# A fused attention, Fourier and token-mixing kernel: a loop over pairs of chunks in place of unrolled chunks, and another place for the split of z

### What is the reference?

```python
# weights w = softmax over the last axis of weight_gen (B, S, H=8, K=7); B, S, D = 4, 4224, 192
x1 = einsum('bshk,bskhg->bshg', w, windows of 7 tokens of x)         # attention over a window
X  = np.fft.fft(np.fft.fft(x1, axis=1), axis=2)                      # Fourier mixing
u  = x1 + np.real(X)
un = (u - mean) / np.sqrt(var + 1e-6)
x2 = u + np.maximum(un @ w_ch1, 0.0) @ w_ch2
theta = x2 @ w_theta
zr, zi = x2 * np.cos(theta), x2 * np.sin(theta)
yr = np.einsum('ts,bsd->btd', w_tok_r, zr)                           # the token mixing
yi = np.einsum('ts,bsd->btd', w_tok_i, zi)
u3 = x2 + yr + yi
return u3 + np.maximum(u3 @ w_ch, 0.0)
```

### What was edited?

Three things. In TensorE's, VectorE's and ScalarE's programs the nine unrolled chunks 1 to 9 become a loop over c2, run four times with an odd and an even chunk in its body, and chunk 9 behind it. The seven splits of z, which were beside the products 6 of pair 1 and 4, 5 and 6 of pairs 2 and 3, are now beside the products 5 of pair 1 and 1, 3 and 5 of pairs 2 and 3. And within a product the split of z now comes behind the split of the weights, on VectorE and ScalarE, where it was ahead of it; ScalarE's own wait for the product before is gone.

```diff
--- before.py
+++ after.py
@@ -360,7 +360,7 @@
         RAW_OF = {0: 0, 3: 1, 6: 3}
         SUM_OF = {1: 0, 2: 1, 4: 2, 5: 3}
 
-        ZPLACE = {1: {6: 0}, 2: {4: 1, 5: 2, 6: 3}, 3: {4: 4, 5: 5, 6: 6}}
+        ZPLACE = {1: {5: 0}, 2: {1: 1, 3: 2, 5: 3}, 3: {1: 4, 3: 5, 5: 6}}
 
         def unit(c, p, i):
 
@@ -905,14 +905,14 @@
                 r_here(c, jj, i4)
                 for i in range(STEPS):
                     add_r(c, p, i4, i)
-                    if not last and i in ZPLACE.get(i4, ()):
-                        low_z(3 * (c + 1) + jj, par, jj, ZPLACE[i4][i])
                     if last and i4 == 3 and i > 4:
                         low_left(c, i)
                     elif last and i4 == 3:
                         low_next(c, i)
                     else:
                         low_w(c, p + 1, i, (i4 + 1) % 2)
+                    if not last and i in ZPLACE.get(i4, ()):
+                        low_z(3 * (c + 1) + jj, par, jj, ZPLACE[i4][i])
 
             def low_next(c, i):
 
@@ -977,8 +977,10 @@
                 step_m(0, 0, i4, 1)
             dve.wait_ge(rl_in, 16)
             chunk(0, 0, 1)
-            for c in range(1, NG - 1):
-                chunk(c, c % 2)
+            with dve.Fori(0, (NG - 3) // 2) as c2:
+                chunk(2 * c2 + 1, 1)
+                chunk(2 * c2 + 2, 0)
+            chunk(NG - 2, 1)
 
 
             LAST = NG - 1
@@ -1360,13 +1362,12 @@
             def step_m(c, jj, i4, par):
                 last = isinstance(jj, int) and jj == 3
                 for i in range(STEPS):
-                    if not last and i in ZPLACE.get(i4, ()):
-                        act.wait_ge(mm_done, mixed(c, pair(jj, i4), i - 1))
-                        high_z(3 * (c + 1) + jj, par, jj, ZPLACE[i4][i])
                     if last and i4 == 3 and i > 4:
                         left_w(c, i)
                     else:
                         next_w(c, jj, i4, i)
+                    if not last and i in ZPLACE.get(i4, ()):
+                        high_z(3 * (c + 1) + jj, par, jj, ZPLACE[i4][i])
 
             def left_m(c):
                 for i in (5, 6):
@@ -1415,8 +1416,10 @@
             for i4 in range(2, 4):
                 step_m(0, 0, i4, 1)
             chunk(0, 0, 1)
-            for c in range(1, NG - 1):
-                chunk(c, c % 2)
+            with act.Fori(0, (NG - 3) // 2) as c2:
+                chunk(2 * c2 + 1, 1)
+                chunk(2 * c2 + 2, 0)
+            chunk(NG - 2, 1)
 
 
             LAST = NG - 1
@@ -1720,8 +1723,10 @@
             for i4 in range(1, 4):
                 step_m(0, 0, i4, 0)
             chunk(0, 0, 1)
-            for c in range(1, NG - 1):
-                chunk(c, c % 2)
+            with pe.Fori(0, (NG - 3) // 2) as c2:
+                chunk(2 * c2 + 1, 1)
+                chunk(2 * c2 + 2, 0)
+            chunk(NG - 2, 1)
 
 
             LAST = NG - 1
```

### Where does the old version spend its time?

One profiled execution on the slowest core, in us unless ns is written; L12 is line 12 of the kernel. 1 busy time (PEld: TensorE's weight loads), 2 busy tenths in 40 slices (PEclk: granted clock), 3 DMA queues, 4 the chain that ended last, 5 costly groups with the idle time before them and its releaser, 6 DMA issues.

```text
span 3148.5 us, 57324 instructions
## 1 busy us (share of the span) xinstructions
PE 3039.9 (97%) x17542; PEld 2873.3 (91%) x17542; DVE 2445.8 (78%) x4263; ACT 1323.5 (42%) x2474; POOL 1635.5 (52%) x1536
## 2 busy tenths in 40 slices
PE   6888889999999899999999999999999999999999
PEld 4666469989898899999999999999999999999999
DVE  8887667777778787878878787887878787887776
ACT  2222346666666443433334333433433343333443
POOL 7897026766667554545445453545545454543221
PEclk9999999999999999999999999999999999999999
DMA  7775742332333666666666565665656666565442
GB/s 246 272 279 194 263 148 101 113 115 101 116 111 121 218 228 218 237 216 226 228 219 233 204 241 208 229 237 212 234 205 238 217 231 224 221 230 172 133 150 65
DMA packets 213450, 618.45 MB, mean 196 GB/s; under 512 B 20288, under 2 KB 61504, under 8 KB 211200
## 3 DMA queue, kind: packets, MB, share of 16 engines
q1 hardware_dynamic: 203600, 603.19, 53.9%
q10 hardware_dynamic: 9696, 13.37, 1.5%
HBM read 399.82 MB, written 216.66 MB: 196 GB/s over the span
## 4 chain that ended last, share of the span: by engine, by line
PE 84%; POOLq 6%; DVE 3%; issue 2%; DMA 1%; POOL 1%; SPq 1%; ACT 1%; DVEq 0%; ACTq 0%
PE banks L1657 63%; PE banks L1485 11%; POOLq L1078 6%; PE banks L1595 4%; PE banks L1597 3%; PE banks L1581 2%; POOL head L1076 1%; PE banks L1734 1%; DMA m_scr<-mst 1%; DVE zl L835 0%; DVE hl L810 0%; SPq L467 0%; PE banks L1571 0%; DVE wl L830 0%; PE banks L1573 0%
## 5 line engine op out<-in xcount | busy, mean ns | idle before, releaser
L1657 PE MATMUL banks<-zh,wh 128*128 128x384 f32 x3828 | 1286.9, 336 | 13.3 <-DVE rbuf L887 13.3
L1657 PE MATMUL banks<-zh,wl 128*128 128x384 f32 x3828 | 1280.7, 335 | 0.0
L1657 PE MATMUL banks<-zl,wh 128*128 128x384 f32 x3828 | 1280.5, 334 | 0.0
L887 DVE TENSOR_TENSOR rbuf<-rbuf,banks 128x384 f32<-128x384 f32 x1168 | 646.2, 553 | 312.1 <-PE banks L1657 274.2
L1657 PEld LDWEIGHTS banks<-zh,wh 128*128 128x128 f32 x3828 | 719.9, 188 | 14.5 <-DVE wl L830 7.3
L1657 PEld LDWEIGHTS banks<-zl,wh 128*128 128x128 f32 x3828 | 719.9, 188 | 0.0
L1657 PEld LDWEIGHTS banks<-zh,wl 128*128 128x128 f32 x3828 | 719.5, 188 | 0.0
L1111 POOL TENSOR_TENSOR wsum<-wraw 128x384 f32<-128x384 f32 x176 | 179.6, 1021 | 1021.0 <-DVE wl L830 895.8
L1302 ACT ACTIVATE wh<-wsum 128x384 fp32r<-128x384 f32 x704 | 370.8, 527 | 722.9 <-PE banks L1657 701.5
L1302 ACT ACTIVATE wh<-wraw 128x384 fp32r<-128x384 f32 x528 | 278.5, 528 | 492.8 <-PE banks L1657 492.8
L830 DVE TENSOR_TENSOR wl<-wsum,wh 128x384 fp32r<-128x384 f32 x664 | 446.0, 672 | 34.3 <-ACT wh L1302 5.1
(11 more groups left out here) (147 smaller groups left out, 4276.7 us busy)
## 6 DMA issues: line engine op xcount, KB each, us to landing
wraw<-w_pairs SPq DMA_DIRECT2D x176, 768.0 KB, 6.7
rbuf<-y_scr SPq DMA_DIRECT2D x176, 768.0 KB, 5.7
y_scr<-rbuf SPq DMA_DIRECT2D x160, 768.0 KB, 4.0
xin<-x_pad SPq DMA_DIRECT2D x22, 1728.0 KB, 8.1
z_scr<-zsc SPq DMA_DIRECT2D x33, 768.0 KB, 4.1
zraw<-z_scr SPq DMA_DIRECT2D x33, 768.0 KB, 7.2
x_scr<-x1s SPq DMA_DIRECT2D x22, 576.0 KB, 3.0
t_scr<-tst ACTq DMA_DIRECT2D x44, 288.0 KB, 4.3
```

The source lines that it names most:

```text
L887: dve.tensor_tensor(part, part, dst(k, i), ALU.add).then_inc(r_done, 1)
L1657: last = pe.matmul(dst, l[w][:, q, :], r[par][:, operand, q, :], start=starts and q == 0 and t == 0, stop=q == 2 and t == 2, skip_group_ch ...
```

### What were the times without the change?

| what | value |
|---|---|
| median of 3 runs | 3150.78 us (3150.33 to 3151.44) |
| the profiled execution | 3150.33 us, span 3148.5 us, mean granted clock 0.989 |
| TensorE busy | 3039.9 us (97%) |
| VectorE busy | 2445.8 us (78%) |
| ScalarE busy | 1323.5 us (42%) |
| GpSimd busy | 1635.5 us (52%) |
| DMA | 618.45 MB, mean 196 GB/s |
| instruction queues | q8 77 packets, 1.26 MB; q14 77 packets, 0.63 MB |

### What was expected?

The prediction took TensorE to set the pace of the token mixing, with the split's move giving nothing back. It added 3.9 us for the loop's jumps to 3150.8 us, giving 3154.7 us, range 3149 to 3172.

### What happened to the run time?

Change in run time: +1.5%.

The changed kernel takes 3199.03 us (median of 4 runs, 3197.74 to 3200.37), the kernel before beside it 3151.11 us: a ratio of 1.0152, 95% interval 1.0135 to 1.0170, so 48 us slower. The profiled execution has a span of 3198.9 us and a mean granted clock of 0.988, against 0.989 before: the clock is no part of it.

The account below looks back on a forecast made before the run.

Parts of the forecast that it names:

- the split's move costs nothing: Token mixing: moving z's split gives back nothing in steady state; VectorE's extra 0.55 us operations at seven products are absorbed already.
- an average slack of 0.31 us for each product: VectorE in token mixing: (200 - 160) / 128 = 0.31 us of slack in each product.
- the loop costs 3 x 1.3 = 3.9 us: New outer loop around two chunks: three jumps back, each leaving TensorE idle about 1.3 us, 3.9 us added.
- the arithmetic for the waits isn't exposed: Semaphore wait values from two registers: VectorE has 0.31 us slack per product, and most work runs under the operation before.
- The way in which I let the time be clearly slower: Wait arithmetic not hidden: TensorE loses 20 ns at each of 1035 products, 21 us, for 3175 us; slower had 0.30.
- fewer code loads save nothing: Code loads in the changed programs: fewer of them give no gain, since TensorE never waits for them.

### Why was the prediction wrong?

The cause of the 48 us, stated outright: the two splits of z that the change puts beside product 1 of pairs 2 and 3 run while GpSimd makes its sums of weight blocks, and put behind the split of the weights they make two VectorE operations in a row that such sums lengthen, between two additions. The split of z then takes up to 1.37 us instead of 0.55 us, the addition of product 2 on VectorE ends too late, and TensorE waits at product 4, twice in each pass that splits z: 1.5 us in each of 29 passes, 44 us. What is left, some 4 us, is about what the three jumps back of the new loop cost: 7 us with the loop alone, 4 to 10 us by its interval. With the splits at products 3, 4 and 5 instead of 1, 3 and 5, and all else as in the changed kernel, it took 3155.3 us against 3148.6 us of the kernel before; with GpSimd's sums made short in the changed kernel it took 3156.8 us.

**That the split's move costs nothing.** This step failed. The prediction said that moving the split by a few products neither gives nor takes, since VectorE's extra 0.55 us operations are absorbed already. It took 0.55 us as the price of a split wherever it stands, and an average slack of 0.31 us for each product. Both numbers were right for the old places: there every split of z in two chunks took 0.549 to 0.551 us. The price hangs on what GpSimd does at that moment: a split that starts while a sum is under way ends some 0.4 us after that sum, so that 0.55 us become up to 1.37 us. GpSimd's sums of weights, of 1.0 to 1.4 us each, run in the first three or four of the seven products of pairs 2 and 3. The slack that counts is not the average but that between one addition and the product two places on that needs it. The trace before showed both halves of this, though not at product 1 itself: in pairs 2 and 3 the splits of the weights took 0.8 to 0.9 us at product 0 and 0.56 us at product 1, where they started 0.06 us ahead of a sum and the sum took 1.38 us instead of 1.01 us. The prediction read neither VectorE's durations by place nor GpSimd's timeline.

**That the order within a product is free.** The prediction didn't speak of it. Alone, at the old places, it cost 0.06% with an interval that holds zero; the new places alone, with the old order, cost 0.40%; both together 1.48% without the loop. Ahead of the weights' split, the split of z at product 1 of pair 3 started 0.01 us before a sum of GpSimd and took 0.55 us, and only the weights' split behind it was lengthened, to 1.37 us; the additions on either side lay 2.23 us apart. In the changed kernel both were lengthened, to 1.20 and 1.37 us, and the additions lay 3.13 us apart. So a pass lost 0.4 to 0.55 us with the old order, in pair 2 alone, and 1.5 us with the new one.

**That the loop costs 3 x 1.3 = 3.9 us.** The jumps did cost some microseconds, but not in the way that was predicted, and that 3.9 us was of the right size is luck. The prediction took a pause of TensorE's own, as the loop of the stage before had shown, 1.3 us put down to issue. What the runs showed is a pause of VectorE: behind its jump back it issues nothing for 2.8 to 3.0 us, the addition comes late, and TensorE stands for 1.6 to 1.9 us waiting for it. With the loop alone the kernel took 3155.6 us against 3148.6 us, a ratio of 1.0022 (1.0012 to 1.0031, that is 4 to 10 us), with just three stalls of TensorE, 5.2 us together.

**That the arithmetic for the waits isn't exposed.** Right: with the loop alone no product between the jumps had a wait. The way in which I let the time be clearly slower, 20 ns at each product by register arithmetic, was the wrong one; its size of 21 us was also too small for what came.

**That fewer code loads save nothing.** No run shows a gain from them, and there were hardly fewer: the two instruction queues moved 154 packets, 1.89 MB, before and 156 packets, 1.79 MB, with the loop. The loop alone is slower.

What stays open is the exact share of places and order, since they are not additive, why a pass with the new places alone lost 0.55 us at first and 0.4 us later, and what in VectorE's jump back takes its 2.8 to 3.0 us.

### What carries over to other kernels?

Before an operation is moved to spread the load, look at what GpSimd runs at the new moment, and read the durations there on both engines, not the average of the line. Where two operations overlap, see which starts first: it can be that the neighbour kept its usual time only because it did. An operation that fills slack on average can still fall between an addition and the product that waits for it; ask which wait ends last at that very product. Try the place and the order of a move separately and together: here 0.40% and 0.06% made 1.48%.

### What did the runs show of the hardware?

- A VectorE operation of 384 columns with both inputs in SBUF takes 0.55 us alone. Started well before the end of a GpSimd operation with inputs in SBUF, it ends some 0.4 us after that one, and takes 0.8 us with 0.38 us of it left and 1.37 us with 0.95 us left. One with one input in a bank takes 0.54 to 0.56 us in either case.
- The operation that starts first keeps its time. In the kernel before, from 1100 to 3000 us, 111 such splits started ahead of a GpSimd sum: all took 0.56 us, and the sums 1.28 to 1.41 us.
- So GpSimd gets longer as well: the third sum of weights takes 1.0 us at its shortest and 1.4 us at its longest.
- A loop whose body holds two chunks costs VectorE 2.8 to 3.0 us without an instruction at each jump back, and TensorE 1.6 to 1.9 us behind it, while the jumps of the inner loops over jj leave no gap on TensorE.
